# Six levels instead of seven in a routing search

**Trace summary.** The page is one execution under the profiler, slowest core; times in us unless marked ns, Lnnn a source line. Parts: engine busy times, 40 slices in busy tenths (PEclk is TensorE's granted clock), DMA queues, the critical chain, the costliest instruction groups (busy, mean ns, idle before and its releaser), DMA issues.

```text
span 1053.2 us, 18490 instructions
## 1 busy us (share of the span) xinstructions
PE 929.9 (88%) x6432; PEld 823.9 (78%) x6432; DVE 560.3 (53%) x1886; ACT 440.8 (42%) x1297; POOL 385.4 (37%) x452
## 2 busy tenths in 40 slices
PE   4775898999999999898999999955799899999995
PEld 3554687878888988787889989945688788889995
DVE  4887776766566566565532232244446565653221
ACT  4776565545444544544421121114133334445531
POOL 2444344322222223222211212206147565568641
PEclk9787999999999999999999999966899999999998
DMA  5443222102110200110000000015325444456511
GB/s 135 94 110 98 63 70 52 32 17 58 30 25 16 59 19 21 51 29 21 2 31 1 1 30 1 1 48 172 109 76 186 123 129 135 138 159 185 158 40 31
DMA packets 88651, 72.56 MB, mean 69 GB/s; under 512 B 63184, under 2 KB 63344, under 8 KB 88560
## 3 DMA queue, kind: packets, MB, share of 16 engines
q1 hardware_dynamic: 84096, 60.99, 20.5%
q0 software_dynamic: 3072, 9.44, 2.9%
q10 hardware_dynamic: 1392, 0.96, 0.3%
HBM read 61.93 MB, written 9.44 MB: 68 GB/s over the span
## 4 chain that ended last, share of the span: by engine, by line
PE 77%; DVE 12%; ACT 5%; issue 3%; DMA 2%; POOL 0%; SPq 0%; ACTq 0%; POOLq 0%; DVEq 0%
PE bank L545 19%; PE bank L562 19%; PE bank L678 10%; PE bank L695 9%; PE bank L524 4%; PE bank L498 4%; PE bank L510 3%; PE bank L605 3%; ACT prob L725 2%; DVE hot L999 1%; DVE prob L868 1%; PE bank L577 1%; DVE prob L882 1%; DVE kD_lo L893 1%; PE bank L659 1%
## 5 line engine op out<-in xcount | busy, mean ns | idle before, releaser
L1062 POOL TENSOR_TENSOR h_lo<-hid,h_hi 128x384 fp32r<-128x384 f32 x96 | 96.9, 1010 | 336.0 <-ACT h_hi L763 336.0
L1035 POOL TENSOR_TENSOR w_lo<-ew_stage,w_hi 128x512 fp32r<-128x512 f32 x110 | 139.2, 1287 | 80.0 <-ACT w_hi L801 79.4
L763 ACT ACTIVATE h_hi<-hid 128x384 fp32r<-128x384 f32 x96 | 50.3, 524 | 217.0 <-PE bank L562 183.7
L914 DVE TENSOR_SCALAR hid<-bank,alpha 128x384 f32<-128x384 f32 x96 | 59.2, 617 | 140.1 <-PE bank L545 139.1
L562 PE MATMUL bank<-wo_hi,h_hi 128*128 128x512 f32 x288 | 116.8, 406 | 0.0
L562 PE MATMUL bank<-wo_lo,h_hi 128*128 128x512 f32 x288 | 114.5, 398 | 0.0
L562 PE MATMUL bank<-wo_hi,h_lo 128*128 128x512 f32 x288 | 114.2, 396 | 0.0
L545 PE MATMUL bank<-x_hi,wi_hi 128*128 128x384 f32 x384 | 88.9, 354 | 14.7 <-ACT x_hi L758 11.8
L882 DVE CUSTOM_DVE_ANT_0 prob<-bank,bias 128x256 f32<-128x256 f32 (+2 forms) x160 | 56.9, 391 | 78.8 <-PE bank L498 74.9
L801 ACT ACTIVATE w_hi<-ew_stage 128x512 fp32r<-128x512 f32 x128 | 77.2, 622 | 32.0 <-DMA ew_stage<-moe_w 31.6
L545 PE MATMUL bank<-x_hi,wi_lo 128*128 128x384 f32 x384 | 85.9, 346 | 0.0
(11 more groups left out here) (139 smaller groups left out, 2158.2 us busy)
## 6 DMA issues: line engine op xcount, KB each, us to landing
ew_stage<-moe_w SPq DMA_DIRECT2D x64, 512.0 KB, 3.7
y_rows<-y_row SPq DMA_DIRECT2D x18, 256.0 KB, 2.1
raw_q<-q SPq DMA_DIRECT2D x64, 64.0 KB, 2.5
raw_k<-k SPq DMA_DIRECT2D x64, 64.0 KB, 2.5
raw_v<-v SPq DMA_DIRECT2D x64, 64.0 KB, 2.0
y_row<-moe_w_in SPq DMA_DIRECT2D x16, 256.0 KB, 3.1
y_row<-moe_w_out SPq DMA_DIRECT2D x16, 256.0 KB, 2.7
bias<-c_bias ACTq DMA_DIRECT2D x1, 768.0 KB, 5.3
```

What stands on the lines that cost most here:

```text
L763: s.activation(h_hi[:, n % 2, :], hid[:, n % 2, :], ACT.Copy).then_inc(h_hi_done, 1)
L914: step(v.tensor_scalar(hid[:, k, :], h, 0.0, alpha[:, f:f + 1], ALU.min, ALU.mult))
L1035: eng.tensor_sub(half_of(w1_lo, w2_lo, n, h), ew_stage[:, n % NSTAGE, h * D:(h + 1) * D], half_of(w1_hi, w2_hi, n, h)).then_inc(signal, 1)
L1062: g.tensor_sub(h_lo[:, n % 2, :], hid[:, n % 2, :], h_hi[:, n % 2, :]).then_inc(h_lo_done, 1)
```

**Timings so far.**

- median of 3 runs: 1054.12 us (1053.75 to 1054.91)
- profiled execution: its own time, its span: 1054.97 us, 1053.2 us
- busy share PE / PEld / DVE / ACT / POOL: 88% / 78% / 53% / 42% / 37%
- chain that ended last: PE / DVE / ACT / issue / DMA: 77% / 12% / 5% / 3% / 2%
- routing and experts, from about 690 us to the end: 363 us

**Task.**

```python
logits = x @ w_gate                       # 2304 tokens x 8 experts
order = np.argsort(-logits.flatten())
for idx in order:                         # best pair first
    tok, e = idx // E, idx % E
    if assigned[tok] >= 0 or counts[e] >= cap:    # cap = 2304 // 8 = 288
        continue
    assigned[tok] = e
    counts[e] += 1
for e in range(E):
    out[assigned == e] = np.maximum(x[assigned == e] @ w1[e], 0) @ w2[e]
```

**Change tried.** The 32 bits are cut into six levels in place of seven. The steps of the upper levels go from 5 + 5 + 5 + 5 bits to 6 + 6 + 6, those of the lower ones from 4 + 4 + 4 to 5 + 5 + 4, so the thresholds per level go from 32, 32, 32, 32, 16, 16, 16 to 64, 64, 64, 32, 32, 16. Tiles sized by the widest level grow; some small areas of a PSUM bank move to make room, and the attention bias is put into the memory that the second part uses again.

```diff
-HIGH_SHIFTS = [27, 22, 17, 12]
-LOW_SHIFTS = [8, 4, 0]
+HIGH_SHIFTS = [26, 20, 14]
+LOW_SHIFTS = [9, 4, 0]
 SHIFTS = HIGH_SHIFTS + LOW_SHIFTS
 NHIGH, LEVELS = len(HIGH_SHIFTS), len(SHIFTS)
-FANS = [32] * NHIGH + [16] * len(LOW_SHIFTS)
+FANS = [1 << i - j for i, j in zip([32] + SHIFTS, SHIFTS)]
...
-        bias = sb("bias", [P, H, 3 * P], bf16)
...
         mid = ExitStack()
+        bias = sb("bias", [P, H, 3 * P], bf16, mid)
...
-        reached, thr, pos = bank[6][:, 8:8 + E], bank[6][:, 32:32 + FAN], bank[6][:, 64:64 + 2 * TT]
-        tok = bank[6][:SLOTS, 112:112 + 2 * SG]
+        reached, thr, pos = bank[6][:, 8:8 + E], bank[6][:, 32:32 + FAN], bank[6][:, 300:300 + 2 * TT]
+        tok = bank[6][:SLOTS, 400:400 + 2 * SG]
```

**Effect.** The kernel got slower: 1062.53 us (median of 12 runs, 1058.59 to 1067.76) against 1054.82 us (12 runs, 1052.85 to 1060.46). Runs more than 1.5% above the fastest of their kernel (three in one experiment, one in another) count as slow and are left out of the ratios. The profiled execution took 1063.33 us, its span is 1061.5 us.

What follows compares the result with a forecast made beforehand. The lone search chain bounds the first expert, TensorE the other seven. The terms 0.5 - 4.2 - 0.5 + 1 = -3.2 us gave 1050.9 us, range 1046.5 to 1055.5.

Steps and rivals of the forecast that it cites:

- lone search of the first expert: First expert's search, overlapped by nothing: 11.8 us before, 12.4 us after, a loss of about 0.5 us.
- seven levels fewer: Other seven experts, search laid between matmuls: each level costs TensorE 0.6 us, so 4.2 us saved.
- shorter sums: Other seven experts: the sums of known levels get shorter, saving some 0.5 us.
- wider weight loads: TensorE's 21 counts with wider weights: take back about 1 us, an estimate.
- mostly hide: Wider compares add about 1.5 us of DVE per expert, mostly hidden: DVE busy 27.56 of 40 us, three plan steps free.
- move along with it: Earlier winner moves the weight loads forward, but the waits behind them move too; no size given.
- strongest way to the other side: Wide compares queue on DVE; 21 wide counts wait about 0.3 us each, some 6 us; near 1057 us; slower: 0.13.

**Why the prediction was wrong.**

It forecast 1050.9 us, 3.2 us saved; the kernel took 1062.53 us, 7.7 us lost. The main cause is not the search but what its shorter length moved. With a level less, each expert's winner, ranking and loads stand four steps earlier in the static plan. There the vector engine's long instructions, above all its weight remainders (`w_lo`, the low part of a weight that is split in two), come ahead of a short one (`e_lo`, 0.45 us) that TensorE waits for. A remainder takes 0.68 us alone but 3.1 to 3.5 us while GpSimd is at work on its own; the kernel before had two such long ones, the changed kernel four. With four empty plan steps in place of the missing level the changed kernel took 1056.78 us, so that 5.7 of the 7.7 us were gone. With the 14 late remainders given to GpSimd in both kernels, they took 1051.95 and 1051.32 us, each known to about 3 us: 7.1 of the 7.7 us were gone, and the waits for `e_lo`, 5.1 us longer by the change, were 0.7 us longer.

Point by point:

- **The lone search of the first expert, forecast +0.5 us, cost 1.7 us.** The compare was right (1.42 us a pair, 1.4 forecast), but a level took 2.86 us, not 2.4: its 18 counts, which start behind the first half of the compare, go on for 1.3 us instead of 0.77, as their weight loads take 1.21 us in all in place of 0.68, and the next thresholds are also 64 wide. The term was mis-sized because it widened only the compare.
- **TensorE's work between the experts' matmuls came to about -1.5 us.** The forecast was -4.2 us for seven levels fewer, -0.5 for shorter sums and +1 for wider weight loads, together -3.7 us. The prediction took a level's cost as one number for all levels, and no row stood behind its 1 us for the wider loads. By medians at full clock the counts and thresholds of an expert held TensorE 6.20 us before and 5.99 us after. The counts of 64 thresholds cost 0.754 instead of 0.627 us, 2.7 us over 21 of them, and the sums over 64 columns 0.12 us more each.
- **The step that failed: that the wider compares "mostly hide" and the waits behind the earlier winner "move along with it".** A busy share of 27.56 of 40 us says nothing of order. The vector engine ran its instructions in the order of its program (`e_lo` began at 981.35 us, as the 3.17 us remainder ahead of it came to its end), and a wait of TensorE for a short one is set by what stands before it. TensorE's waits after 740 us grew from 21.9 to 24.9 us. With the wide levels kept and four empty plan steps in place of the missing level, the waits were 21.9 us again and the kernel took 1056.78 us. With the old narrow levels and the routing moved forward, the waits for `e_lo` were those of the changed kernel (8.6 and 4.6 us, against 8.7 and 4.6).
- **The clock was left out.** The profiled run spent 41.0 us at half clock after 740 us, against 20.5 us before; over all runs the mean granted clock was 0.937 against 0.943. The longest stretch, 907 to 920 us, began behind a wait of 1.30 us for a wide compare. With useless matmuls put ahead of seven of the waits the mean clock was 0.943 and the kernel took 1059.02 us, 3.5 us less with more work. The Trainium skill, "TensorE: Matmul & The Clock Gate", section "HAM oscillation — how this bites in real kernels", describes waits for DMA that put the clock back to its lower level, so that the work behind them is slow as well. This trace agrees behind the wait of 1.30 us, which was one for the vector engine; behind waits of 2.0 and 2.1 us in the kernel before the clock stayed up.
- **The sum.** +1.7 (lone search), -1.5 (TensorE's work) and +3.0 (waits) make 3.2 us; the other 4.5 of the 7.7 us are put down to the clock by difference, and that is not shown closely. An estimate from the profiled pair gives more: an expert's matmul starts 240 ns after the one ahead of it at half clock and 132 ns at full clock, so 20.5 us more at half clock cost about 9.2 us. Against that, the first search began 2.6 us earlier in the changed kernel's profiled run (691.73 against 694.28 us). So it did in every profiled kernel with the routing moved forward (690.9 to 691.9 us, the others 693.4 to 694.3 us); no run shows why.
- **The strongest way to the other side was named in part.** It put 0.3 us of waiting on each of 21 wide counts; waits for the compares came to 1.5 us in all from 740 us on. The queue on the vector engine was right, but the instruction that stood behind it was `e_lo`, not the compare.

Open: how much of the loss goes through the waits alone and how much through the clock. The changed kernel without the late remainders still has a mean clock of 0.937, against 0.942 for the kernel before treated likewise, though it waits less (16.0 against 18.1 us); in its profiled run 10.2 us at half clock, from 909 us on, still follow a wait of 0.70 us for a wide compare. And width is not free: seven levels with three wide ones at the old positions took 1068.84 us, 1.0117 of before; the saved level pays for most of that.

**What to carry to other kernels.**

In a static interleaving a shorter side chain is also a moved one: before counting what it saves, list which long instructions of an in-order engine now stand ahead of the short ones that the bounding engine waits for. Price a wait of TensorE with the clock that it may lose, not by its length alone. And take the price of a step from its own shape: a search level with 64 thresholds held TensorE 754 ns for its counts, one with 32 held it 627 ns.

**What the runs showed of the hardware.**

- A vector subtraction with two SBUF inputs, 128x512, takes 0.68 us alone and 3.13 to 3.48 us where GpSimd works through the same kind back to back. In these traces it waits for a pause, not for the one instruction under way: at 978.26 us the second of four GpSimd remainders of about 1.3 us was near its end, and the vector engine's ended 3.17 us later, 0.56 us behind the last of the four (975.87 to 980.87 us). Another began at 933.53 us, while GpSimd issued a DMA and 0.4 us ahead of two GpSimd remainders (933.93 to 936.45 us), and ended behind both, at 937.01 us.
- A wait of 1.30 us was followed by 13 us at half clock, another of 1.97 us at 980 us by 3.4 us, and in the kernel before waits of 2.0 and 2.1 us at 973 and 1003 us by none; with the late remainders on GpSimd, a wait of 0.70 us at 905 us was followed by 10.2 us. The length of a wait does not tell by itself what the clock does. Repeated runs of the changed kernel scatter with their clock, from 0.942 (1058.59 us) to 0.927 (1067.76 us).
- Weight loads in bf16 took 87, 93 and 117 ns for 16, 32 and 64 columns; between other matmuls at full clock 18 counts held TensorE 622, 627 and 754 ns. From 16 to 32 columns the width cost next to nothing, at 64 it did.
